# Two column sums of a weight matrix, computed on GpSimd instead of VectorE

**Profile.** How to read it: one execution, slowest core, us unless ns; L and a number is a source line. 1 busy time by engine, 2 the same in 40 slices (tenths; PEclk the granted TensorE clock), 3 DMA queues, 4 the chain that set the end, 5 groups by cost and what they waited for, 6 DMA issues and landing times.

```text
span 604.3 us, 13035 instructions
## 1 busy us (share of the span) xinstructions
PE 592.9 (98%) x5356; PEld 539.6 (89%) x5356; DVE 398.6 (66%) x647; ACT 303.8 (50%) x654; POOL 134.0 (22%) x145
## 2 busy tenths in 40 slices
PE   8899999999999999999999999999999999999997
PEld 4678889999999999999999899999899999999996
DVE  5899988698454895545974549955469644485334
ACT  3888654485442574342854316753238443284421
POOL 5720163101521303510025123044100230000200
PEclk9999999999999999999999999999999999999999
DMA  8954140212212213021022212130210200000001
GB/s 267 293 199 175 31 157 2 78 46 77 78 31 86 85 37 109 9 78 46 2 78 77 62 54 85 44 111 0 78 46 2 78 1 1 16 31 1 1 1 44
DMA packets 14506, 40.74 MB, mean 67 GB/s; under 512 B 2160, under 2 KB 7408, under 8 KB 14448
## 3 DMA queue, kind: packets, MB, share of 16 engines
q1 hardware_dynamic: 14448, 39.91, 20.6%
HBM read 35.18 MB, written 4.72 MB: 66 GB/s over the span
## 4 chain that ended last, share of the span: by engine, by line
PE 89%; DVE 7%; DMA 1%; issue 1%; ACT 1%; SPq 0%; POOL 0%; DVEq 0%; ACTq 0%; POOLq 0%
PE acc L484 14%; PE att_hid L484 14%; PE acc L486 13%; PE acc L485 13%; PE att_hid L485 13%; PE att_hid L486 13%; PE att_hid L558 2%; PE sc_ps L504 1%; PE att_hid L584 1%; DMA const<-consts 1%; PE sc_ps L524 1%; DVE w_lo L1016 1%; PE att_hid L617 1%; DVE conv_sb L1113 1%; DVE conv_sb L1115 1%
## 5 line engine op out<-in xcount | busy, mean ns | idle before, releaser
L484 PE MATMUL acc<-ring_hi,w_hi 128*128 128x440 f32 (+1 forms) x420 | 154.4, 368 | 1.0 <-issue 0.7
L486 PE MATMUL acc<-ring_hi,w_lo 128*128 128x440 f32 (+1 forms) x420 | 151.6, 361 | 0.0
L485 PE MATMUL acc<-ring_lo,w_hi 128*128 128x440 f32 (+1 forms) x420 | 151.5, 361 | 0.0
L1163 DVE SCALAR_TENSOR_TENSOR ring_lo<-att_hid,ring_hi 128x440 fp32r<-128x440 f32 (+1 forms) x84 | 51.2, 613 | 110.4 <-ACT ring_hi L852 110.0
L852 ACT ACTIVATE ring_hi<-att_hid 128x440 fp32r<-128x440 f32 (+1 forms) x84 | 44.7, 533 | 115.6 <-PE att_hid L486 115.6
L484 PE MATMUL att_hid<-x_hi,w_hi 128*128 128x440 f32 (+1 forms) x252 | 94.2, 374 | 0.1
L485 PE MATMUL att_hid<-x_lo,w_hi 128*128 128x440 f32 (+1 forms) x252 | 91.6, 363 | 0.0
L486 PE MATMUL att_hid<-x_hi,w_lo 128*128 128x440 f32 (+1 forms) x252 | 91.2, 362 | 0.0
L484 PEld LDWEIGHTS acc<-ring_hi,w_hi 128*128 128x128 f32 x420 | 78.9, 188 | 6.6 <-issue 1.3
L485 PEld LDWEIGHTS acc<-ring_lo,w_hi 128*128 128x128 f32 x420 | 78.9, 188 | 5.3 <-issue 0.9
L486 PEld LDWEIGHTS acc<-ring_hi,w_lo 128*128 128x128 f32 x420 | 78.8, 188 | 5.0
(11 more groups left out here) (166 smaller groups left out, 946.3 us busy)
## 6 DMA issues: line engine op xcount, KB each, us to landing
raw_n<-rkv_n SPq DMA_DIRECT2D x22, 576.0 KB, 3.9
rk<-rk_t SPq DMA_DIRECT2D x22, 448.0 KB, 4.2
w_raw<-weights SPq DMA_DIRECT2D x10, 768.0 KB, 7.7
out<-x SPq DMA_DIRECT2D x18, 220.0 KB, 2.2
v_turned<-v_odd SPq DMA_DIRECT2D x18, 96.0 KB, 4.0
first_raw_n<-rkv_n SPq DMA_DIRECT2D x2, 576.0 KB, 12.2
first_rk<-rk_t SPq DMA_DIRECT2D x2, 448.0 KB, 9.1
out<-x SPq DMA_DIRECT2D x3, 218.0 KB, 2.4
```

The costliest lines, as they stand in the source:

```text
L484: mm(ps, lh, rh, start=start, stop=False)
L485: mm(ps, lh, rl, start=False, stop=False)
L486: return mm(ps, ll, rh, start=False, stop=stop)
L1163: stt(ring_lo[:, tile % RING, 0:n], hid[f % 2][:, 0:n], 0.0, f32_of(ring_hi[:, tile % RING, 0:n]), ALU.max, ALU.subtract).then_inc(dve_fl, 1)
```

**Old kernel.**

| what | value |
|---|---|
| median time of 3 runs | 605.29 us (605.27 to 605.45) |
| the profiled execution: its time, its span | 606.24 us, 604.3 us |
| TensorE busy (PE) | 592.9 us, 98% of the span |
| VectorE busy (DVE) | 398.6 us, 66% |
| ScalarE busy (ACT) | 303.8 us, 50% |
| GpSimd busy (POOL) | 134.0 us, 22% |
| chain of waits, by engine | PE 89%, DVE 7%, DMA 1%, issue 1%, ACT 1% |

**Reference program.**

```python
# attention, per token t (B=4, H=8, S=768, D=48)
y[:, :, t] = einsum('bhd,bhde->bhe', rt, state + einsum('bhd,bhe->bhde', u * kt, vt))
state = w * state + einsum('bhd,bhe->bhde', kt, vt)
# layer 1 (384 -> 1024 -> 384)
h = maximum(x @ w_in, 0)
x = h * sigmoid(conv3(h)) @ w_out
# layer 2 (384 -> 1536 -> 384)
xn = (x - mean(x)) / sqrt(var(x) + 1e-6) * g_ln
out = x + maximum(xn @ w_ch1, 0) @ w_ch2
```

**Change tried.** The function `weigh` moves from the VectorE program to the GpSimd program, with a semaphore of GpSimd's (`pool_gs`) in place of `dve_gs`. In GpSimd's list, `weigh` 1 stands before `cv` 5 and `weigh` 2 behind it; in VectorE's list both are gone. The additions and their operands are the same. `tt` is `nc.gpsimd.tensor_tensor` in the new place.

```diff
 DVE_FIRST:
-    ... ("x2_low", 2), ("weigh", 1), ("x_sum", 5),
-    ("weigh", 2), ("flow", 0), ("centre", 1), ("flow", 1), ...
+    ... ("x2_low", 2), ("x_sum", 5),
+    ("flow", 0), ("centre", 1), ("flow", 1), ...
 POOL_FIRST:
-    ... ("ruk", 5), ("cv", 4), ("cv", 5),
-    ("sums", 0), ...
+    ... ("ruk", 5), ("cv", 4), ("weigh", 1),
+    ("cv", 5), ("weigh", 2), ("sums", 0), ...
 product "means", j = 1, 2:
-                    pe.wait_ge(dve_gs, 2 * j)
+                    pe.wait_ge(pool_gs, 2 * j)
 VectorE program:
-            def weigh(j):
-                a, b, c = [w_raw[:, PIECE_AT[f"c1_{j}"] + k * 512:PIECE_AT[f"c1_{j}"] + (k + 1) * 512] for k in range(KT)]
-                dve.wait_ge(act_gs, j)
-                tt(g_sum[j][:, :], a, b, ALU.add).then_inc(dve_gs, 1)
-                dve.wait_ge(dve_gs, 2 * j - 1)
-                tt(g_sum[j][:, :], g_sum[j][:, :], c, ALU.add).then_inc(dve_gs, 1)
 GpSimd program:
+            def weigh(j):
+                a, b, c = [w_raw[:, PIECE_AT[f"c1_{j}"] + k * 512:PIECE_AT[f"c1_{j}"] + (k + 1) * 512] for k in range(KT)]
+                pool.wait_ge(act_gs, j)
+                tt(g_sum[j][:, :], a, b, ALU.add).then_inc(pool_gs, 1)
+                pool.wait_ge(pool_gs, 2 * j - 1)
+                tt(g_sum[j][:, :], g_sum[j][:, :], c, ALU.add).then_inc(pool_gs, 1)
```

More of the change, by code:

```diff
@@ L124 @@
     ("conv", 7), ("low", 5), ("gated", 6), ("gated", 7), ("low", 6), ("low", 7), ("masked", 5, 0), ("dots", 5),
-    ("w_low", 4), ("masked", 5, 1), ("x2_low", 0), ("x2_low", 1), ("x2_low", 2), ("weigh", 1), ("x_sum", 5),
-    ("weigh", 2), ("flow", 0), ("centre", 1), ("flow", 1), ("w_low", 5), ("x_low", 5), ("w_low", 6), ("flow", 2),
+    ("w_low", 4), ("masked", 5, 1), ("x2_low", 0), ("x2_low", 1), ("x2_low", 2), ("x_sum", 5),
+    ("flow", 0), ("centre", 1), ("flow", 1), ("w_low", 5), ("x_low", 5), ("w_low", 6), ("flow", 2),
     ("sum_low", 0), ("flow", 3), ("scale", 6), ("dots", 6), ("off_mean", 0), ("off_mean", 1), ("centre", 2),
@@ L344, in build @@
         act_xh = sem("act_xh")
-        dve_gs = sem("dve_gs")
+        pool_gs = sem("pool_gs")
         act_half, act_set, dve_pow = sem("act_half"), sem("act_set"), sem("dve_pow")
@@ L1177, in _ @@
             each_unit(DVE_PLAN, {
-                "w_low": w_low, "weigh": weigh, "centre": centre, "scale": scale, "masked": masked, "state": new_state, "mid": mid_state, "dots": dots,
+                "w_low": w_low, "centre": centre, "scale": scale, "masked": masked, "state": new_state, "mid": mid_state, "dots": dots,
                 "x_sum": x_sum, "x_low": x_low, "conv": conv, "gated": gated, "low": low, "x2_low": x2_low, "sum_low": sum_low,
@@ L1253, in sums @@
                 tt(row_sum[:, 0:n], o, c, ALU.add).then_inc(pool_sum, 1)
-            each_unit(POOL_PLAN, {"pad": pad, "rk": rk_product, "ruk": ruk, "cv": cv, "kd": kd, "sums": sums}, POOL_FIRST)
+            each_unit(POOL_PLAN, {"pad": pad, "weigh": weigh, "rk": rk_product, "ruk": ruk, "cv": cv, "kd": kd, "sums": sums}, POOL_FIRST)
 def kernel(r, k, v, w, u, moe_w_in, moe_conv_w, moe_w_out, moe2_g_ln, moe2_w_ch1, moe2_w_ch2):
```

**Effect.** The kernel now needs 0.52% more time.

The changed kernel takes 609.00 us (median of 9 executions, 607.02 to 609.69); the kernel before took 605.29 us (median of 9, 604.73 to 606.73). The ratio is 1.0052, with a 95% interval of 1.0037 to 1.0067: slower by half a per cent. On the means it is 608.59 - 605.46 = 3.1 us.

What follows compares the result with a forecast made beforehand. VectorE was taken to set the pace in the first block of columns up to 65.18 us, TensorE behind it; 605.3 + 2.0 us for the first pair's collision, 0 for the other terms, gave 607.3 us, range 605.2 to 608.2 us.

Steps and rivals of the forecast that it cites:

- No gain from taking the four sums off VectorE: Near 70 to 73 us VectorE's next step also waits for a ScalarE copy ending at 73.31 us: gain about 0.
- The first pair on GpSimd collides with VectorE where VectorE sets the pace, and VectorE loses nearly the length of each sum: From 56.5 us, in the first block of columns, two 1.3 us sums delay VectorE 1.2 us each at most; counted 2.0.
- The second pair costs nothing: It falls beside VectorE steps that read PSUM and is needed only at 77 us: 0 us.
- GpSimd yields to VectorE's unbroken run: Rival: GpSimd gets its turns only after 65 us, leaving about 605.3 us; a time within 0.2% was given 0.28.
- TensorE has no slack and is full from there, so the delay reaches the end: At the TensorE product at 65.18 us: TensorE alone is the chain behind it, so the 2.0 us delay reaches the end.

**Why the prediction missed its range, with the right mechanism.**

The forecast was 607.3 us, 2.0 us over before, with a range of 605.2 to 608.2 us; 609.00 us were measured, 3.7 us over before on the medians and 3.1 us on the means. Point by point:

- *No gain from taking the four sums off VectorE.* Right. Their place, near 70 to 73 us, turned into idle time: the next step waits 2.01 us for a ScalarE copy, which waits for TensorE. With the second pair alone moved, the kernel took 605.74 us against 605.76.
- *The first pair on GpSimd collides with VectorE where VectorE sets the pace, and VectorE loses nearly the length of each sum.* Right, and this is the main cause of the slowdown. Two sums were priced at up to 2.3 us and counted as 2.0; VectorE's steps beside them took 1.70 us instead of 0.61 and 2.22 instead of 1.14, 2.17 us in all, and the stretch of the trace around them took 85.59 us instead of 83.40, 2.19 us more. With the same four sums on GpSimd, but the first pair placed some 11 us later, the kernel took 606.02 us against 605.89 of before: the loss is gone. With the first pair alone moved it took 609.19 us, all of it. The Trainium skill, "SBUF — State Buffer", section "Who interferes with whom", states the rule: a VectorE instruction with two SBUF inputs contends with a GpSimd instruction that reads SBUF, since its second input comes through a shared read interface, and issue order decides who blocks. The traces agree: such steps, begun behind a GpSimd sum, waited 1.09 and 1.08 us, while steps with one operand in PSUM kept their 1.93 us beside the second pair; and a GpSimd product begun 0.16 us behind such a VectorE step took 2.28 us instead of 0.83.
- *The second pair costs nothing.* Right: the 605.74 us against 605.76 above.
- *GpSimd yields to VectorE's unbroken run* (the rival, which would have left the time of before). It did not: its two sums took 1.63 and 1.53 us, against 1.28 undisturbed, and got their turns between VectorE's steps.
- *TensorE has no slack and is full from there, so the delay reaches the end*, one to one, with nothing added. This is the step that failed. The delay reaches the end, but what it does to TensorE on the way was left out of the sum. TensorE stands idle for 2.07 us in one piece, which it did not before, and in five of the nine executions the granted clock over the span was 0.996 or 0.997. In the one execution of that kind that was traced (of the kernel with the first pair alone moved) the clock fell to 0.50, the level of 1.2 GHz, about 1 us after the idle piece had ended and was at full again before 70 us, at a cost of 1.0 us in that stretch of the trace. Of the nine, those with the lower clock took 609.2 us on the mean, the others 607.8. Five in nine of this difference of 1.4 us are 0.8 us, so that 2.2 + 0.8 = 3.0 us of the 3.1 us of the means are accounted for. The size comes out again over all 25 executions with such an idle piece (the changed kernel in two series, the first pair alone, a delay of VectorE alone): 13 at full clock lay 2.3 us above before on the mean, 12 at the lower clock 3.7 us. The kernel before was at 0.999 to 1.0 in all 33 executions whose clock was recorded. Four needless VectorE sums of 2.19 us, put into the kernel before at the same place without touching GpSimd, brought the low clock in three of seven executions and 2.4 us on the mean.
- *The range.* Its top stood 0.9 us above the forecast, while executions of the kernel before alone spread over 2 us. With the clock as a second term the top belonged near 610 us.

What stays open: that the idle piece itself is what lowers the clock is not shown. It was tried by filling the piece with needless products. The low clock then did not appear in five executions, but the time did not fall (609.48 us); in the one trace of it 1.1 us more than before were spent behind the first unit, where TensorE's waits near 345 and 428 us, which have no releaser in the profile, add up to 2.09 us against 0.69. In a second series of the changed kernel the three executions at full clock lay 3.0 us above before rather than 2.2, so the account of 3.0 out of 3.1 us comes out less well there; whether such waits grow behind the delay, or were long by chance, so few executions do not tell.

**What to carry to other kernels.**

A GpSimd step that reads SBUF is not free beside VectorE: here each sum of 1.28 us held up a VectorE step with two SBUF operands by 0.8 to 1.1 us. Put it beside steps that read PSUM, or where TensorE and not VectorE ends the waits; here moving the first pair by one place in GpSimd's list gave back the whole loss. And where a delay empties TensorE, price not only the delay but also the granted clock behind it, which here went with 1.0 to 1.4 us on top of 2.2, in about half of the executions.

**What was not expected of the hardware.**

- In one trace TensorE's clock fell to 0.50 behind an idle piece of 2.07 us, while products ran: 0.73, 0.50 and 0.92 in three stretches of 2 us. In two traces of the changed kernel it stayed at 1.00 behind the same piece. Over the span the lower clock came in about half of the executions of the same program: 5 of 9 and 2 of 5 of the changed kernel, none of 33 of the kernel before and none of 22 of the two kernels that moved sums without delaying TensorE.
- One profiled execution of each kernel would have shown 0.8 us, where the means differ by 3.1: starts (0.58 us apart) and waits behind the first unit (0.81 us apart) vary by a quarter of the effect. A difference of parts within the trace, 85.59 against 83.40 us, was the steady number: the repeated trace of the changed kernel had 85.56.
